# Attention weights into two MLPs on one core: another order of the work around the softmax, and the last sums of squares taken directly

## What was changed

- The closing sums of squares: the chunk before the last is no longer added to the running sum in PSUM in one instruction of 1,024 columns. Instead q's half and then k's half each take four chained sums of 256 columns: the two rows of the running sum, the two rows of the chunk before the last, and the last one.
- On TensorE the last chunk's scores for the first half come ahead of q's norm, and the three warming matmuls ahead of the transposition of e are removed. The two behind it stay.
- On VectorE the second half of e is formed ahead of eT_low of the first half, its maximum right behind that; the first slot's sums move ahead of w_in_lo 5, and the slot's low part ahead of w_in_lo 6 and v_lo 4. Two splits of w_in instead of three come ahead of the first exponential, and the splits and v copies behind it are in another order.
- GpSimd waits with slot 2's sums for the last product of slot 0, and one g_lo moves behind three additions.

```diff
--- before.py
+++ after.py
@@ -18,9 +18,9 @@
 KQ_FIRST = 6
 RING = 4
 G_SLOTS = 2
-EARLY = 3
-
-WARM_START, WARM_SOFTMAX, WARM_TURN = 9, 3, 2
+EARLY = 2
+
+WARM_START, WARM_TURN = 9, 2
 
 
 def build(nc, kq_in_dram, v, tau, w_in, w_out, w_gv, w_out2, out):
@@ -519,6 +519,9 @@
                     if k == 1:
 
                         pool.wait_ge(v_split_dve, 4)
+                    if k == 2:
+
+                        pool.wait_ge(product_mm, products(("h", 0, 0), 6))
                 else:
                     pool.wait_ge(gv_in[n % 2], 16 * (k + 1))
 
@@ -688,7 +691,7 @@
                 act.wait_ge(piece_in[n % 3], 16 * (n // 3 + 1))
                 if n == 0:
                     act.wait_ge(score_done, CB)
-                    act.wait_ge(summed, CHUNKS)
+                    act.wait_ge(norm_sum, 2)
                 if n == HG:
                     act.wait_ge(W_mm, len(W_BLOCKS))
                 nc.scalar.activation(piece_halves(n)[0], pieces[n % 3][:, :, :], ACT.Copy).then_inc(piece_hi, 1)
@@ -730,19 +733,20 @@
                                      ACT.Copy).then_inc(eT_hi_done, 1)
 
             exp(0)
+            split_w_in(2)
             v_hi_(0, 4)
-            v_hi_(0, 6)
             eT_high(0)
             split_w_in(3)
-            v_hi_(0, 3)
             exp(1)
+            v_hi_(0, 6)
+            eT_high(1)
             split_w_in(4)
-            eT_high(1)
-            split_w_in(5)
             act.wait_ge(att_step, STEP["sum"])
             W_copy(0)
             W_copy(1)
+            split_w_in(5)
             W_copy(2)
+            v_hi_(0, 3)
             v_hi_(0, 1)
             split_w_in(6)
             slot_hi_(("h", 0, 0))
@@ -852,20 +856,24 @@
             for r in range(ROUNDS - 1):
                 for slot in range(KQ_SLOTS):
                     add(r, slot)
-            for slot in range(KQ_SLOTS - 1):
+            for slot in range(KQ_SLOTS - 2):
                 add(ROUNDS - 1, slot)
 
-
-            dve.wait_ge(squared, CHUNKS)
-            dve.wait_ge(summed, CHUNKS - 1)
+            two, one = sq[:, (KQ_SLOTS - 2) % 2], sq[:, (KQ_SLOTS - 1) % 2]
+            dve.wait_ge(summed, CHUNKS - 2)
             for n, half in enumerate((slice(C, 2 * C), slice(0, C))):
-                nc.vector.tensor_tensor(asum[:, half], sq_sum[:, 1, half], sq[:, (KQ_SLOTS - 1) % 2, 0, half],
-                                        ALU.add).then_inc(summed if n else asum_step, 1)
-                if n == 0:
-                    dve.wait_ge(asum_step, 1)
-                else:
-                    dve.wait_ge(summed, CHUNKS)
-                nc.vector.tensor_tensor(asum[:, half], sq_sum[:, 0, half], asum[:, half], ALU.add).then_inc(norm_sum, 1)
+                dve.wait_ge(squared, CHUNKS - 1)
+                nc.vector.tensor_tensor(asum[:, half], sq_sum[:, 0, half], two[:, 0, half],
+                                        ALU.add).then_inc(asum_step, 1)
+                dve.wait_ge(asum_step, 3 * n + 1)
+                nc.vector.tensor_tensor(asum[:, half], sq_sum[:, 1, half], asum[:, half],
+                                        ALU.add).then_inc(asum_step, 1)
+                dve.wait_ge(asum_step, 3 * n + 2)
+                nc.vector.tensor_tensor(asum[:, half], asum[:, half], two[:, 1, half],
+                                        ALU.add).then_inc(asum_step, 1)
+                dve.wait_ge(squared, CHUNKS)
+                dve.wait_ge(asum_step, 3 * n + 3)
+                nc.vector.tensor_tensor(asum[:, half], asum[:, half], one[:, 0, half], ALU.add).then_inc(norm_sum, 1)
 
             def v_sums_(which):
                 v11, t2_, v12, t1, v21, t4, v22 = (v_input(0, m) for m in range(7))
@@ -1039,11 +1047,13 @@
             dve.wait_ge(rq_mm, 1)
             nc.vector.tensor_copy(rq[:, :], ps[:, NORM_Q, 0:C]).then_inc(att_step, 1)
 
-            def e_and_max(c):
+            def e_of(c):
                 dve.wait_ge(score_done, c + 1)
                 dve.wait_ge(att_step, STEP["rq"])
                 nc.vector.scalar_tensor_tensor(e[:, c, :], ps[:, SCORE + c, 0:C], rk[:, c:c + 1], rq[:, :],
                                                ALU.mult, ALU.mult).then_inc(att_step, 1)
+
+            def max_of(c):
                 dve.wait_ge(att_step, STEP[f"e_{c}"])
                 nc.vector.tensor_reduce(negmax[:, c:c + 1], e[:, c, :], AX_X, ALU.max, negate=True).then_inc(att_step, 1)
 
@@ -1053,27 +1063,30 @@
                 nc.vector.tensor_tensor(eT_lo[:, :, cols], ps[:, ET[c], 0:C].rearrange("p (d c) -> p d c", d=CB),
                                         eT_hi[:, :, cols].bitcast(F32), ALU.subtract).then_inc(eT_done, 1)
 
-            e_and_max(0)
-            for n in range(EARLY):
-                w_in_lo_(n)
+            e_of(0)
+            max_of(0)
+            w_in_lo_(0)
+            w_in_lo_(1)
+            e_of(1)
+            eT_low(0)
+            max_of(1)
+            w_in_lo_(2)
+            w_in_lo_(3)
             v_sums_(1)
-            eT_low(0)
-            e_and_max(1)
-            w_in_lo_(3)
-            v_sums_(2)
             dve.wait_ge(e_done, CB)
             nc.vector.tensor_scalar(rsum[:, :], esum[:, :], 1e-9, None, ALU.add).then_inc(att_step, 1)
             dve.wait_ge(att_step, STEP["sum_eps"])
             nc.vector.reciprocal(rsum[:, :], rsum[:, :]).then_inc(att_step, 1)
             eT_low(1)
+            v_sums_(2)
             v_sums_(3)
             w_in_lo_(4)
+            first_slot_sums()
             w_in_lo_(5)
             v_lo(0)
-            first_slot_sums()
+            slot_lo_(("h", 0, 0))
             w_in_lo_(6)
             v_lo(4)
-            slot_lo_(("h", 0, 0))
             v_lo(1)
             v_lo(2)
             v_lo(3)
@@ -1086,9 +1099,9 @@
             slot_lo_(("h", 0, 1))
             g_lo(("h", 0, 0), 0)
             last_sums(("h", 0, 0))
-            g_lo(("h", 0, 0), 1)
             u2_add(("h", 0, 1))
             u3_add(("h", 0, 1))
+            g_lo(("h", 0, 0), 1)
             c22_add(("h", 0, 1))
             piece_lo_(0)
             g_lo(("h", 0, 0), 2)
@@ -1261,8 +1274,8 @@
 
             for chunk in tail[:-1]:
                 scores(chunk, (0,))
+            scores(tail[-1], (0,)).then_inc(score_done, 1)
             norms(1, NORM_Q, C)
-            scores(tail[-1], (0,)).then_inc(score_done, 1)
             norms(2, NORM_K, 0)
             for chunk in tail:
                 mm = scores(chunk, (1,))
@@ -1276,7 +1289,6 @@
                         mm = nc.tensor.matmul(ps[:, NORM_Q, d * P:(d + 1) * P], ones[:, :], diag[:, d, :],
                                               start=True, stop=True)
                     mm.then_inc(rq_mm, 1)
-            keep_warm(WARM, WARM_SOFTMAX)
 
             def transpose(c):
                 pe.wait_ge(e_done, c + 1)
```

## The program it belongs to

```python
def _attn_ref(q, k, v, tau):
    qn = q / (np.linalg.norm(q, axis=1, keepdims=True) + 1e-06)
    kn = k / (np.linalg.norm(k, axis=1, keepdims=True) + 1e-06)
    s = kn.transpose(0, 2, 1) @ qn / tau
    s = s - s.max(-1, keepdims=True)
    a = np.exp(s)
    a /= a.sum(-1, keepdims=True) + 1e-09
    return (v @ a).astype(np.float32)

def _moe_ref(x, w_in, w_out):
    h = x @ w_in
    return np.maximum(0.01 * h, h) @ w_out

def _moe2_ref(x, w_gate, w_val, w_out):
    gate = 1.0 / (1.0 + np.exp(-(x @ w_gate)))
    return (gate * (x @ w_val)) @ w_out
# x = attention output; x = _moe_ref(x, ...); result = _moe2_ref(x, ...)
```

## Where the time went without the edit

| | before |
|---|---|
| median of 3 runs | 1076.85 us (1076.72 to 1077.76) |
| profiled execution, own time | 1078.52 us |
| its span in the trace | 1076.6 us |
| granted TensorE clock, mean | 1.00 |
| busy: PE (matmul) | 1070.7 us, 99% |
| busy: DVE (VectorE) | 818.0 us, 76% |
| busy: ACT (ScalarE) | 577.1 us, 54% |
| busy: POOL (GpSimd) | 159.3 us, 15% |

### Its profile

How to read it: one execution, slowest core, us unless ns; L and a number is a source line. 1 busy time by engine, 2 the same in 40 slices (tenths; PEclk the granted TensorE clock), 3 DMA queues, 4 the chain that set the end, 5 groups by cost and what they waited for, 6 DMA issues and landing times.

```text
span 1076.6 us, 13806 instructions
## 1 busy us (share of the span) xinstructions
PE 1070.7 (99%) x4856; PEld 900.5 (84%) x4856; DVE 818.0 (76%) x1254; ACT 577.1 (54%) x993; POOL 159.3 (15%) x164
## 2 busy tenths in 40 slices
PE   9999999999999999999999999999999999999998
PEld 8878888888888888888888888888888888999897
DVE  6998899986578786568777568777667878666877
ACT  7987665545454445455455455455445444555443
POOL 5441236500002110002210001111000221000000
PEclk9999999999999999999999999999999999999999
DMA  9623725354134334143333324333322433422430
GB/s 359 246 109 141 260 107 172 140 192 142 69 136 143 109 131 143 68 142 116 124 136 96 116 103 143 137 106 124 118 103 103 141 134 126 142 98 84 161 114 35
DMA packets 30438, 144.55 MB, mean 134 GB/s; under 512 B 3233, under 2 KB 4257, under 8 KB 30369
## 3 DMA queue, kind: packets, MB, share of 16 engines
q1 hardware_dynamic: 30368, 143.67, 38.1%
HBM read 119.14 MB, written 24.51 MB: 133 GB/s over the span
## 4 chain that ended last, share of the span: by engine, by line
PE 95%; ACT 2%; DVE 1%; DMA 1%; issue 0%; SPq 0%; ACTq 0%; DVEq 0%
PE ps L1212 31%; PE ps L1213 31%; PE ps L1216 31%; ACT sq L570 2%; ACT kq_split L567 1%; DMA kq_first<-in_kq_dram 1%; PE ps L1244 0%; DVE ps L849 0%; DVE w_in_lo L1018 0%; PE ps L1307 0%; PE ps L1308 0%; PE ps L1311 0%; SPq L365 0%; PE ps L1220 0%; DVE ring L1013 0%
## 5 line engine op out<-in xcount | busy, mean ns | idle before, releaser
L1212 PE MATMUL ps<-yx,ring 128*128 128x512 f32 (+1 forms) x504 | 195.2, 387 | 0.0
L1216 PE MATMUL ps<-yx,ring 128*128 128x512 f32 (+1 forms) x504 | 194.4, 386 | 0.0
L1213 PE MATMUL ps<-yx,ring 128*128 128x512 f32 (+1 forms) x504 | 194.4, 386 | 0.0
L978 DVE TENSOR_TENSOR gp<-blocks,gp 128x512 fp32r<-128x512 f32 (+1 forms) x192 | 129.4, 679 | 71.1 <-ACT blocks L652 69.9
L670 ACT ACTIVATE gp<-second 128x512 fp32r<-128x512 f32 (+1 forms) x144 | 89.2, 624 | 175.5 <-DVE second L990 173.4
L646 ACT ACTIVATE gp<-blocks 128x512 fp32r<-128x512 f32 (+1 forms) x144 | 89.1, 619 | 134.0 <-DVE blocks L947 110.5
L1212 PE MATMUL ps<-gp,wo_hi 128*128 128x512 f32 (+1 forms) x384 | 147.9, 385 | 0.0
L1213 PE MATMUL ps<-gp,wo_lo 128*128 128x512 f32 (+1 forms) x384 | 147.9, 385 | 0.0
L1216 PE MATMUL ps<-gp,wo_hi 128*128 128x512 f32 (+1 forms) x384 | 147.8, 385 | 0.0
L935 DVE TENSOR_TENSOR u<-ps,s 128x512 f32<-128x512 f32 (+1 forms) x120 | 81.3, 678 | 80.9 <-PE ps L1216 78.7
L1212 PE MATMUL ps<-vx,ring 128*128 128x512 f32 (+1 forms) x336 | 129.7, 386 | 0.3 <-DVE ring L1013 0.2
(11 more groups left out here) (135 smaller groups left out, 1735.6 us busy)
## 6 DMA issues: line engine op xcount, KB each, us to landing
ring<-weight_slots SPq DMA_DIRECT2D x100, 896.0 KB, 4.6
weight_slots<-ring SPq DMA_DIRECT2D x20, 896.0 KB, 4.6
kq_first<-in_kq_dram SPq DMA_DIRECT2D x18, 512.0 KB, 6.7
v_raw<-in_v_dram SPq DMA_DIRECT2D x10, 512.0 KB, 4.7
out_dram<-second SPq DMA_DIRECT2D x5, 1024.0 KB, 8.4
piece<-in_w_out_dram SPq DMA_DIRECT2D x14, 256.0 KB, 3.4
kq_more<-in_kq_dram SPq DMA_DIRECT2D x5, 512.0 KB, 7.5
w_in_raw<-in_w_in_dram SPq DMA_DIRECT2D x2, 1024.0 KB, 10.2
```

Of the source, the lines that this page charges most:

```text
L978: nc.vector.tensor_tensor(g_block(group, b, 1), block_tile(group, b), g_block(group, b, 0).bitcast(F32), ALU.subtract).then_inc(g_split, 1)
L1212: nc.tensor.matmul(acc, w_h, x_h, start=start, stop=False, skip_group_check=more)
L1213: nc.tensor.matmul(acc, w_l, x_h, start=False, stop=False, skip_group_check=more)
L1216: return nc.tensor.matmul(acc, w_h, x_l, start=False, stop=stop, skip_group_check=more)
```

## Measured

The edit hardly moved the run time (+0.44%).

| | before | after |
|---|---|---|
| median | 1076.87 us (1076.72 to 1077.76, 6 runs) | 1081.69 us (1080.14 to 1082.69, 6 runs) |
| ratio | | 1.0044 (95% interval 1.0034 to 1.0054) |
| profiled execution, own time / span | 1078.52 / 1076.6 us | 1081.64 / 1079.7 us |
| mean granted clock of that execution | 1.00 | 0.998 |

The kernel became slower by 4.8 us, 0.4% and clear of the interval. The two traces differ by 3.1 us only, because the profiled execution of before was one of its longer ones: 20 later executions of it had spans of 1074.7 to 1076.5 us, 15 of them at most 1075.2.

The account below looks back on a forecast made before the run. TensorE was taken to bound the kernel, its matmuls back to back from about 75 us, so only its waits in the opening counted. -0.15 - 0.2 + 0.7 + 0.3, less overlap, gave +0.4 us: 1077.2 us, range 1076.0 to 1078.3.

Parts of the forecast that it names:

- The two sums: Closing sums of squares: q's ready near 40.7 instead of 41.13 us, k's near 42.45 instead of 41.91, scores about 0.3 us later.
- The clock: TensorE's granted clock over the kernel: stays at 1.00, since no new gap is long.
- The missing warming: Ahead of e's transposition: it starts about 0.35 us sooner, the first W product gains only about 0.15 us.
- w_in_lo 5 and v_lo: First slot: fifth W product waits about 0.7 us for its low part; later v_lo 1 costs perhaps 0.3 us.
- the slot's old wait: TensorE's 0.22 us idle between 56 and 58 us in the kernel before, entered in the total as -0.2 us.
- Only the opening can move: TensorE runs matmuls back to back from about 75 us, so only last squares to first slot can change.
- The sum: Total over the kernel: -0.15 - 0.2 + 0.7 + 0.3, less part absorbed where waits hide one another: +0.4 us.

## Review

### Why the prediction was wrong

**The outcome.** The change was forecast at +0.4 us (1077.2); it cost 4.8 us (1081.69 against 1076.87). Its two halves, each run alone, make up the loss: the new closing sums with the new score order cost 2.3 us (1079.05 against 1076.73) and everything else, the missing warming and the later orders, 2.3 us (1079.07). In the first half the main cause is the granted clock, which falls to 0.50 behind a 1.13 us idle stretch of TensorE in four executions of six and costs 1.5 to 1.6 us there. In the second it is stalls of TensorE in the opening, which cost more than they were put at, and then VectorE, which falls behind around slot 1 and loses more time to GpSimd up to the end of the first pair.

**The two sums: right.** I put q's sum 0.45 us sooner and k's 0.54 us later, at 42.45 us. The trace after runs its last scores 0.53 us earlier than the one before; with that added they came at 40.7 and 42.5 us. The longer chain of k's sums was to delay the scores behind it by 0.3 us; with the new sums alone at full clock e's transposition came 0.48 us later.

**The clock: wrong, and the failed step.** I wrote that the clock stays at 1.00 since no new gap is long. My own figures had the gap: q's norm could start near 41 us at the latest, k's only at 42.45. I counted the 0.3 us by which the scores move and not the idle stretch that it contains. The old order had spread the same waiting: 0.56 us ahead of q's norm, then scores, then k's norm. In the trace after the clock stood at 0.50 through 44 to 46 us and the 256-column matmuls came every 0.21 instead of 0.12 us. With five matmuls put into the gap the clock stayed at 1.00 in all six executions and the first W product came 1.51 us sooner. With the new sums alone in the old kernel, six executions of ten had the fall and were 1.6 us longer (spans about 1077.3 against 1075.7 us); with the old sums none of nine had it. Over all kernels 11 of 20 executions with the 1.13 us stretch had the lower mean clock and none of 36 changed variants without it. The page "TensorE: Matmul & The Clock Gate" of the Trainium skill, Part 1, says that the array's clock is passed at half or full rate by how busy the array has lately been, and that the same kernel can differ from run to run in how many matmuls it starts with at the lower rate, because the monitor isn't aligned to it. These runs agree, with the levels 1.00 and 0.50, and show such a difference inside the kernel too: the fall in six executions of ten.

**The missing warming: right, and not the cause.** I had the transposition sooner without it and the first W product by 0.15 us. The change hid that under the fall of the clock (+1.41 us); with the clock held the product was 0.10 us sooner than before. Putting the three matmuls back into the changed kernel gave 1081.15 us, and one execution of four still had the lower mean clock, so they don't prevent the fall: they stand behind the gap.

**w_in_lo 5 and v_lo: right as waits, too small as terms.** I forecast 0.7 us for the fifth W product's wait for its low part and 0.3 us for v_lo 1 in the second slot product; the trace has 0.70 and 0.16 us of idle time. By TensorE's starts these two cost 0.97 and 0.42 us, and a third stall near 65 us, which I hadn't forecast, 0.44 us; the slot's old wait, which I credited with 0.2 us, had cost 0.48. So with the gap filled and the clock held, TensorE was 0.10 us early at the first W product and 1.33 us late at slot 1, where I had 0.4 us. Yet the wait for w_in_lo 5 isn't a cause by itself: with that instruction alone put back (and the old sums) TensorE waited 0.5 us for the slot and 0.4 us for v_lo instead, and the time was 1079.43 against 1079.07 us. VectorE was idle for 0.74 us in front of the slot's low part then; ScalarE, with two v copies and a split of w_in ahead of the slot's high part, let it wait.

**"Only the opening can move": wrong, and the larger omission.** I took TensorE's busy rows behind 75 us to mean that nothing lost or gained behind them counts. TensorE is busy there, but it is VectorE that has no room: up to the last h group of the first pair it makes a low part of every slot and weight piece, and with its waits for ScalarE's blocks (it is busy for 34.3 of the 40 us from 76 to 116 us before) it needs 10.23 us a group, where TensorE needs 10.20. It doesn't catch up: with the later orders and the old sums VectorE's start in slot 2 was 1.5 us late and in slot 7 2.6 us. About 1.1 us of that arose in one step, between slots 1 and 2, which took 11.3 instead of 10.2 us: one low part had been moved into it, and GpSimd's sums, held back by the wait that the change added, ran beside a pair of subtractions that took 1.82 instead of 1.28 us. No run takes these two edits back. In the kernel with the old sums TensorE was 0.84 us late at slot 1 and 2.29 us late at the first gate product. Most of that growth comes from GpSimd in the later slots: its slot sums are timed by TensorE, and once VectorE is late they fall on VectorE's SBUF subtractions, each of which takes 0.27 us more. With GpSimd held until those were done, the group steps were back at 10.2 us, the lateness grew only from 0.63 to 0.94 us, and the kernel took 1078.08 us instead of 1079.07. "GPSIMD Engine Reference" of the Trainium skill, Specifications, says that GpSimd shares its SBUF interfaces with VectorE and contends with VectorE instructions that have two SBUF inputs; the trace agrees, since subtractions out of SBUF went from 0.68 to 0.95 us and the additions out of PSUM beside the same sums stayed at 0.68.

**The sum.** Forecast +0.4 us = -0.15 - 0.2 + 0.7 + 0.3 less some. Measured in its place at the first gate product: +1.57 us for the clock (107.26 - 105.69), +0.8 us for the longer chain, which holds in the new sums alone at full clock (+0.82), and +2.3 us for the other orders, 1.0 us of which GpSimd's collisions from slot 5 on carry (1079.07 - 1078.08). The first half's 0.8 us was 0.48 us at slot 0; what the later growth comes from is open. With the new sums alone VectorE stood for 0.47 us between two additions near 109 us, with nothing in view that released it late; the same stall of 0.46 to 0.47 us is in all four kernels with the new sums, and there in none of the others. Why executions of one kernel differ by 1.1 us in its last pair stays open; they do so before the change as well. Open too is what the place of the last scores and the longer sums do apart.

### What to carry to other kernels

Taking a wait out of one engine's queue is not enough: add up the idle time that is left in one piece, for 1.13 us in one piece took the clock down in 11 of 20 executions here, and 0.56 us in none of nine. Price a stall by the starts around it, since 0.70 us of idle time cost 0.97 us. And where TensorE is 99% busy, look for the engine that feeds it with no room to spare. If that one is behind, its delay is kept, and work of a third engine that was timed to run beside harmless instructions now meets others.

### What the runs showed that was not expected

- One idle stretch of 1.13 us, after a norm of four one-column matmuls, took the clock to 0.50 in the profiled execution. The mean clock was 0.998 in four executions of six of the changed kernel, six of ten with the new sums alone and one of four with the warming put back; 0.56 us ahead of q's norm did so in none of nine with the old sums.
- A GpSimd addition of 128x128 beside a VectorE subtraction of 128x512 in SBUF took 0.91 instead of 0.46 us, and the subtraction 0.95 instead of 0.68.
- At a clock of 1.00 in the last pair, 448-column matmuls followed at 0.207 us between 1030 and 1034 us in three of the traces (before among them) and at 0.202 to 0.203 us in the five others (after among them), 1.1 us in the whole.
